# Three tiles of a gated layer computed together with fifteen block products for eighteen

**Profile.** The page is one execution under the profiler, slowest core; times in us unless marked ns, Lnnn a source line. Parts: engine busy times, 40 slices in busy tenths (PEclk is TensorE's granted clock), DMA queues, the critical chain, the costliest instruction groups (busy, mean ns, idle before and its releaser), DMA issues.

```text
span 890.2 us, 15753 instructions
## 1 busy us (share of the span) xinstructions
PE 882.3 (99%) x6265; PEld 721.0 (81%) x6265; DVE 456.9 (51%) x757; ACT 393.8 (44%) x786; POOL 318.8 (36%) x408
## 2 busy tenths in 40 slices
PE   8999999999999999999999999999999999999998
PEld 6788888888888887888888877888888888888887
DVE  7745345534462445243225455567566469456541
ACT  6645323332333332333323346556456566455541
POOL 4986325771687169417500003121012220111300
DMA  9653305541544243533460055342053520243000
GB/s 324 198 162 132 101 37 180 180 153 40 182 145 148 88 165 115 175 113 113 182 247 1 0 193 199 126 175 96 1 182 104 182 105 37 89 153 119 26 37 37
DMA packets 42962, 112.20 MB, mean 126 GB/s; under 512 B 3969, under 2 KB 15873, under 8 KB 42881
## 3 DMA queue, kind: packets, MB, share of 16 engines
q1 hardware_dynamic: 38480, 102.49, 33.8%
q10 hardware_dynamic: 4400, 8.65, 2.5%
HBM read 85.04 MB, written 26.08 MB: 125 GB/s over the span
## 4 chain that ended last, share of the span: by engine, by line
PE 97%; DVE 1%; ACT 1%; issue 1%; DMA 0%; DVEq 0%; ACTq 0%
PE up_ps L968 33%; PE acc_ps L1124 22%; PE acc_ps L982 17%; PE att_ps L1038 12%; PE up_ps L1038 7%; PE att_ps L860 2%; PE att_ps L923 1%; PE att_ps L928 1%; PE att_ps L892 1%; PE att_ps L909 1%; PE att_ps L917 1%; ACT A L1200 0%; DVE first_rk L1529 0%; DMA w_u_col<-in_w_u_pairs 0%; DVE first_A L1552 0%
## 5 line engine op out<-in xcount | busy, mean ns | idle before, releaser
L968 PE MATMUL up_ps<-x_cut,w_up 128*128 128x512 f32 x1296 | 307.5, 391 | 0.2 <-ACT x_cut L1213 0.2
L968 PEld LDWEIGHTS up_ps<-x_cut,w_up 128*128 128x128 f32 x1296 | 241.8, 188 | 53.0 <-issue 3.0
L827 POOL TENSOR_TENSOR g_cut<-tmp,g_cut 128x512 fp32r<-128x512 f32 x48 | 61.5, 1296 | 353.0 <-ACT g_cut L1414 353.0
L982 PE MATMUL acc_ps<-g_cut,w_down 128*128 128x512 f32 x648 | 157.7, 390 | 0.0
L982 PEld LDWEIGHTS acc_ps<-g_cut,w_down 128*128 128x128 f32 x648 | 121.3, 188 | 26.0 <-issue 0.6
L1722 DVE TENSOR_TENSOR tmp<-tmp,up_ps 128x512 f32<-128x512 f32 x72 | 49.5, 688 | 154.3 <-PE up_ps L968 154.2
L1271 ACT ACTIVATE g_cut<-tmp 128x512 fp32r<-128x512 f32 x72 | 45.5, 632 | 139.4 <-DVE tmp L1722 139.4
L1038 PE MATMUL att_ps<-x_forms_first,w_in_ring 128*128 128x512 f32 x360 | 95.9, 389 | 0.0
L1265 ACT ACTIVATE tmp<-up_ps 128x512 f32<-128x512 f32 x72 | 43.1, 598 | 109.1 <-PE up_ps L968 109.1
L1727 DVE SCALAR_TENSOR_TENSOR g_cut<-tmp,g_cut 128x512 fp32r<-128x512 f32 x72 | 57.4, 797 | 50.3 <-ACT g_cut L1271 50.3
L1124 PE MATMUL acc_ps<-g_cut,w_out_h 128*128 128x512 f32 x324 | 79.8, 389 | 0.0
(11 more groups left out here) (168 smaller groups left out, 1157.7 us busy)
## 6 DMA issues: line engine op xcount, KB each, us to landing
w_in_ring<-w_in_cut_kept SPq DMA_DIRECT2D x45, 640.0 KB, 3.9
nat<-in_natural SPq DMA_DIRECT2D x20, 704.0 KB, 7.2
rkT<-in_rk_turned SPq DMA_DIRECT2D x20, 512.0 KB, 3.8
w_in_cut_kept<-w_in_cut SPq DMA_DIRECT2D x15, 640.0 KB, 7.6
w_out_cut_kept<-w_out_cut SPq DMA_DIRECT2D x16, 384.0 KB, 6.8
layer_out_T<-stage ACTq DMA_DIRECT2D x6, 768.0 KB, 3.4
x_raws<-layer_out_T SPq DMA_DIRECT2D x6, 768.0 KB, 5.5
outT<-stage ACTq DMA_DIRECT2D x5, 768.0 KB, 3.4
```

Source lines behind the costliest of these rows:

```text
L827: nc.gpsimd.tensor_tensor(out=g_slot(k)[:, LO], in0=held(o), in1=g_slot(k)[:, HI].bitcast(F32), op=ALU.subtract).then_inc(s_low_early, 1)
L968: mm = pe.matmul(up_ps[:, m, :], w_up[i // PB][:, a, m, c, cols], x_cut[:, t % 2, b, c, :], start=(z == 0), stop=(z == len(order) - 1))
L982: mm = pe.matmul(acc_ps[:, j, :], w_down[:, a, i, j * P:(j + 1) * P], g_cut[:, (t * N1 + i) % GR, b, :], start=(i == 0 and z == 0), stop=( ...
```

**Old kernel.**

- time, median of 3 (range): 891.73 us (891.45 to 893.46)
- the profiled execution: time, span: 891.97 us, 890.2 us
- TensorE busy: 882.3 us, 99% of the span
- VectorE, ScalarE, GpSimd busy: 51%, 44%, 36%
- granted TensorE clock: 1.00 in every stretch
- chain that ended last: 97% TensorE
- largest group: x tiles with w_a, w_b: 1296 matmuls

**Computes.**

```python
def reference(r, k, v, w, u, moe_w_a, moe_w_b, moe_w_out, moe2_w_in, moe2_w_out):
    y = attn(r, k, v, w, u)      # linear attention, batch 4, 8 heads, 768 steps, head 48
    x = y.transpose(0, 2, 1, 3).reshape(3072, 384)
    h = (x @ w_a) * (x @ w_b)    # layer 1: 384 -> 1536, two matrices, gated
    x = h @ w_out                # 1536 -> 384
    h = x @ w_in                 # layer 2: 384 -> 2048
    g = h * clip(h + 3, 0, 6) / 6
    return g @ w_out2            # 2048 -> 384
```

**Patch.** Tiles 0 to 2 of layer 1 stay as they are. Tiles 3 to 5 are taken together in 12 units, one for each column of 128 features. With two matrices and three tiles, a unit makes its six results from 15 block products of sums of weight blocks with sums of token blocks, by the same identity as layer 2. The sums of weights of each unit are made on GpSimd, their high parts on ScalarE, the low parts of the first two chunks of five on GpSimd and that of the third on VectorE. The sums of tokens are made on VectorE near the end of the plain tiles. Tile 3's gated products go down in the next unit's gaps; those of tiles 4 and 5 are kept in memory and go down afterwards. Attention's later chunks now lie among the plain tiles (every 4.6 slots of nine matmuls, before every 7), and of layer 2's prepared weights ScalarE now makes the high parts that GpSimd made.

```diff
-PERIOD = 7
-PREP = (2, 5)
+PLAIN = 3
+CHUNK_SLOTS = (9, 15, 21, 27, 33) + tuple(33 + (23 * n + 2) // 5 for n in range(1, 16))
-G_SLOTS = 6
+G_SLOTS = 4
+P1_ORDER = (1, 3, 10, 2, 5, 9, 4, 14, 7, 6, 11, 12, 8, 15, 13)
+IN1_FORMS = ((1, 3, 2, 10, 5), (9, 14, 6, 7, 4), (11, 13, 12, 15, 8))
...
+        def in1_sums(pool, v):
+            raw = (in1_raw0, in1_raw1)[v % 2]
...
+            pool.wait_ge(s_in1_raw[v % 2], 16 * 2 * (v // 2 + 1))
+            if v > 0:
+                in1_ready(pool, 3 * v - 2)
+                in1_ready(pool, 3 * v - 1)
+            in1_step(plus(both(12), raw[:, :, 1], raw[:, :, 2]))
+            in1_step(minus(to(10), a(1), b(1)))
+            pool.wait_ge(s_in1_step, in1_chain[0])
+            in1_step(minus(to(1), to(12), a(0)))
+            in1_step(minus(to(6), a(2), b(0)))
+            pool.wait_ge(s_in1_step, in1_chain[0])
+            in1_step(minus(to(3), b(1), to(1)))
+            plus(to(2), to(1), b(0)).then_inc(s_in1_sum, 1)
+            in1_step(plus(to(7), a(2), b(1)))
+            minus(both(9), flat[:, 0:6:5], twice(b(0))).then_inc(s_in1_sum, 1)
+            minus(both(11), flat[:, 0:6:5], twice(a(2))).then_inc(s_in1_sum, 1)
+
+        def in1_low(pool, n):
+            pool.wait_ge(s_in1_high, n + 1)
+            nc.gpsimd.tensor_tensor(out=ring[:, n % RINGS, :, LO], in0=in1_sum[:, n % 3],
+                                    in1=ring[:, n % RINGS, :, HI].bitcast(F32), op=ALU.subtract).then_inc(s_in1_ready, 1)
+
+        def in1_last_low(dve, v):
+            n = 3 * v + 2
+            dve.wait_ge(s_in1_high, n + 1)
+            dve.tensor_tensor(out=ring[:, n % RINGS, :, LO], in0=in1_sum[:, 2],
+                              in1=ring[:, n % RINGS, :, HI].bitcast(F32), op=ALU.subtract).then_inc(s_in1_last, 1)
...
+        def pool_dense(pool):
+            in1_chain[0] = 0
+            in1_sums(pool, 0)
+            in1_low(pool, 0)
+            in1_low(pool, 1)
+            for v in range(N1):
+                if v + 1 < N1:
+                    in1_sums(pool, v + 1)
+                    in1_low(pool, 3 * v + 3)
+                    in1_low(pool, 3 * v + 4)
+                low_early(pool, 0, v)
...
         def tensor_layer1(pe):
-            for t in range(TILES):
+            for t in range(PLAIN):
...
+        def unit1(pe, v):
+            product1(pe, v, 1)
+            product1(pe, v, 3)
+            product1(pe, v, 10)
+            product1(pe, v, 2)
+            product1(pe, v, 5)
+            product1(pe, v, 9)
+            product1(pe, v, 4)
+            product1(pe, v, 14)
+            product1(pe, v, 7)
+            product1(pe, v, 6)
+            product1(pe, v, 11)
+            product1(pe, v, 12)
+            fill1(pe, v, 0)
+            product1(pe, v, 8)
+            fill1(pe, v, 1)
+            product1(pe, v, 15)
+            fill1(pe, v, 2)
+            product1(pe, v, 13)
+
+        def tensor_triple(pe):
+            for v in range(N1):
+                unit1(pe, v)
+            down2(pe, 0, N1 - 1)
+            for d, until in ((1, N1), (2, N1 - 3)):
+                for n in range(until):
+                    down2(pe, d, n)
...
+        def in1_high(act, n):
+            v, part = divmod(n, 3)
+            act.wait_ge(s_in1_sum, n + 1)
+            act.wait_ge(s_in1_single[part], 16 * (v + 1))
+            if n < RINGS:
+                act.wait_ge(s_y, CHUNKS)
+            else:
+                act.wait_ge(s_prod2, chunk_used(n - RINGS))
+            nc.scalar.activation(ring[:, n % RINGS, :, HI], in1_sum[:, part], ACT.Copy).then_inc(s_in1_high, 1)
...
+        def unit_act1(act, v):
+            copy_s1(act, v)
+            copy_s3(act, v)
+            if v == 0:
+                x1_high(act, 12)
+                x1_high(act, 13)
+            copy_s2(act, v)
+            if v == 0:
+                x1_high(act, 8)
+            copy_s9(act, v)
+            copy_s4(act, v)
+            if v + 1 < N1:
+                in1_high(act, 3 * v + 3)
+            copy_s6(act, v)
+            copy_result(act, v, "f")
+            if v + 1 < N1:
+                in1_high(act, 3 * v + 4)
+                in1_high(act, 3 * v + 5)
+            copy_s8(act, v)
+            copy_result(act, v, "a")
+            high2(act, 0, v)
+            copy_result(act, v, "b")
...
+        def scalar_triple(act):
+            for n in range(3):
+                in1_high(act, n)
+            for v in range(N1):
+                unit_act1(act, v)
+                if v == 0:
+                    evacuate1(act, PLAIN - 1)
+            for n in range(N1):
+                high2(act, 1, n)
...
+        def vector_triple(dve):
+            in1_last_low(dve, 0)
+            x1_low(dve, 12)
+            x1_low(dve, 13)
+            x1_sum(dve, "8 part")
+            x1_sum(dve, "8")
+            for v in range(N1):
+                sum_d_part(dve, v)
+                sum_b_part(dve, v)
+                if v == 0:
+                    x1_low(dve, 8)
+                sum_f(dve, v)
+                sum_a_part(dve, v)
+                merge(dve, v)
+                sum_c(dve, v)
+                sum_a(dve, v)
+                multiply(dve, v, "c")
+                sum_b(dve, v)
+                sum_d(dve, v)
+                multiply(dve, v, "a")
+                multiply(dve, v, "b")
+                if v + 1 < N1:
+                    in1_last_low(dve, v + 1)
...
```

More of the change, by code:

```diff
@@ L74 @@
             (21, 23), (23, 25), (25, 27), (27, 27))
+X1_STEPS = (14, 15, 1, 3, 2, 4, 5, 10, 9, 7, 6, 11, 12, 13, 8)
+X1_AT = {form: n for n, form in enumerate(X1_STEPS)}
+X1_SUMS = ("1", "2+2", "1-2", "4", "5", "7", "6", "11 part", "11", "12 part", "12", "8 part", "8")
+X1_EARLY = (("sum", "1"), ("low", 14), ("sum", "2+2"), ("low", 15), ("sum", "1-2"), ("sum", "4"), ("low", 1), ("low", 3),
+            ("sum", "5"), ("low", 2), ("low", 4), ("low", 5))
+X1_EARLY_SLOT = 86
+X1_LATE_SLOT = 103
+X1_LATE = ((("low", 10), ("sum", "7"), ("sum", "6"), ("low", 9)),
+           (("sum", "11 part"), ("low", 7), ("sum", "11"), ("low", 6)),
+           (("sum", "12 part"), ("low", 11), ("sum", "12")))
+X1_LATE_HIGH = ((10, 9), (7, 6), (11,))
 X_IN = dict(a=7, b=10, c=2, d=14, e=12, f=3)
@@ L300, in slot_d, with chunk_at, early_work, late_work @@
         def slot_d(i):
[L301 to L308, removed]
+            return slot_b(i + LAG) + 1 if i < N1 - LAG else 3 * N1 - (N1 - i)
+        def chunk_at(t, slot, after):
+            return next((B + n for n, at in enumerate(CHUNK_SLOTS) if at + after == 3 * N1 * t + slot), None)
+        def early_work(t, slot, ahead):
+            n = 3 * N1 * t + slot - X1_EARLY_SLOT + ahead
+            return X1_EARLY[n] if 0 <= n < len(X1_EARLY) else None
+        def late_work(t, slot, of):
+            n = 3 * N1 * t + slot - X1_LATE_SLOT
+            return of[n] if 0 <= n < len(of) else ()
+        def in2_event(t, slot, after):
+            q = chunk_at(t, slot, after)
+            return q - B - 3 if q is not None and 0 <= q - B - 3 < PER_PAIR else None
+        def out2_event(t, slot, after):
+            q = chunk_at(t, slot, after)
+            return q - B if q is not None and q - B < PER_PAIR else None
         def y_of(q):
@@ L361, in build, with bank @@
         BANKS = [att_ps[:, 0], att_ps[:, 1], up_ps[:, 1], att_ps[:, 2], up_ps[:, 0]]
-        def bank(u, role):
+        def bank(w, role):
             places = list(range(5))
-            for _ in range(u):
+            for _ in range(w):
                 l, r, x, y, z = places
@@ L588, in sync_fast @@
             load_rk(sp, B + 1)
-            for t in range(TILES - 1):
+            load_out2_raw(sp, 0)
+            load_out2_raw(sp, 1)
+            load_raw(sp, 0)
+            for t in range(PLAIN):
                 for slot in range(3 * N1):
@@ L625, in sync_general @@
             load_x1(sp, 1)
[L626 to L630, removed]
             load_out2_raw(sp, 0)
             load_out2_raw(sp, 1)
-            sp.wait_ge(s_w_cut, LAYER1)
             load_raw(sp, 0)
[L635 to L643, removed]
+            for t in range(PLAIN):
+                for slot in range(3 * N1):
+                    for m in pieces_at(slot) if t == 0 else ():
+                        if m + STAGES < LAYER1:
+                            load_piece(sp, m + STAGES)
+                    if t == 0 and slot == slot_b(N1 - 1):
+                        sp.wait_ge(s_x_cut, 2 * B)
+                        load_x1(sp, 2)
+                    if t == 1 and slot == 0:
+                        sp.wait_ge(s_w_cut, LAYER1)
+                        load_x1(sp, 3)
+                        load_x1(sp, 4)
+                    if (e := in2_event(t, slot, 2)) is not None:
+                        keep_in2(sp, e)
+                    if (e := out2_event(t, slot, 2)) is not None:
+                        keep_out2(sp, e)
+                        if e == PER_PAIR - 1:
+                            sp.wait_ge(s_okept, 16 * PER_PAIR)
```

(199 more changed lines are left out.)

860 lines of the change are left out of this document (500 added, 360 removed).

**Predicted.** TensorE was taken to bound the kernel, busy for all of its 50 us in layer 1 without attention. 891.7 us less 24.3 for matmuls removed plus 2.6 given back made 870.0 us, range 865.5 to 878.

**After the run.** Slower: a run takes 10.3% more time than it did.

The kernel after takes 983.95 us (median of 4 runs, 982.43 to 984.41), the kernel before 892.01 us in the same session: a ratio of 1.1025, 95% interval 1.1006 to 1.1044. That is 92 us slower, where 22 us faster was forecast.

What follows compares the result with a forecast made beforehand.

Steps and rivals of the forecast that it cites:

- The matmuls taken away: Layer 1, tiles 3 to 5: 108 fewer matmuls at 0.225 us each, 24.3 us saved, all on the path.
- GpSimd chain: Units of tiles 3 to 5: GpSimd's added sums and low parts, 10.3 us, closest to filling the 12.2 us available.
- a unit: Tiles 3 to 5, one column of 128 features: 54 matmuls on TensorE, 12.2 us, into which other engines' added work must fit.
- GpSimd's low parts of 640 columns: Units of tiles 3 to 5: two per unit, estimated from the 512-column row at 1.8 us each.
- The rival that was named: Tiles 3 to 5: GpSimd, through ScalarE's in-order high parts, stretches units to 14.8 us, costing 31 us, about 899 us; slower 0.06.
- Attention and the prepared weights, squeezed into three tiles: Plain tiles of layer 1: this work and its GpSimd work, packed closer, give back about 1 us.
- The start of unit 0: First of the 12 units of tiles 3 to 5: 2 to 4 us given back.
- this mechanism: Unit 0: ring's first chunk cut only after the last plain tile's ScalarE work, last three forms still being made; 2 to 4 us.
- the sum itself: Whole kernel: 891.7 - 24.3 + 2.6 = 870.0 us, with 2.6 us for everything given back.

**Why the prediction was wrong.**

**What held.** The matmuls taken away came off as forecast: 3536 of 512 columns became 3428, 108 x 0.2267 = 24.5 us. The units of tiles 3 to 5, whose GpSimd chain was named as the risk, ran without waits but for unit 0: a unit took 12.5 us (from 462.08 to 474.62 us in the trace) where 12.2 was forecast, and GpSimd's low parts of 640 columns 1.57 us where 1.8 was estimated. The rival that was named, every unit stretched by GpSimd's chain through ScalarE's queue, did not come about; in unit 0 alone that chain did hold TensorE up.

**The step that failed.** Attention and the prepared weights, squeezed into three tiles, were given about 1 us, with no row and no working behind it. They cost some 85 us: in the plain tiles TensorE idled some 58 us more than in the kernel before (53.2 us of all its waits, in 18 places, were for VectorE's scaling of the next chunk, 5.0 us for ScalarE's copies), and its matmuls there took some 27 us longer, most of it at the lower clock. Busy shares would not have shown it: VectorE was busy for about half of the time there. What counted was where a piece of work stands in the queue against the moment of its use. The diff had moved the scaling from three slots to one slot ahead (a slot is nine matmuls), behind the product and low part of the last column that TensorE had left. The own weight, begun one slot later than before, and the diagonals and the mask that follow it over two engines had a shorter distance to the next chunk.

**The main cause is this order, and it is shown.** With the scaling alone put back to three slots ahead the kernel took 950.5 us for 983.95. With own weight and diagonals also one slot earlier it took 909.6 us, and the waits of TensorE before attention's weights were 7.2 us for 53.2: order was worth 74 us of a loss of 92. The kernel before, its tiles and distances unchanged, took 916.9 us for 892.0 when its mask and scaling were queued as late. The strongest rival, that chunks 4.6 slots apart leave too little time whatever the order, fell with the kernel of 909.6 us: at the same distance TensorE was busy for 48 to 50 us in 50 over most of the plain tiles. The distance is not without effect: a wait for the late scaling was 1.5 us in the mean at 7 slots and 3.0 us at 4.6.

**The clock.** In the plain tiles of the kernel after, the granted clock was 0.86 and 0.83 in the mean of stretches in which TensorE idled for 10.8 and 12.5 us of 50, and 1.00 in one where it idled for 7.1 us in shorter pieces. It was 1.00 in the units from 450 us on, where TensorE did not idle, and in every stretch of the kernel before. With the order mended it was 1.00 up to 250 us, 0.93 in the 50 us after and 0.83 around the start of unit 0. The Trainium skill, "TensorE: Matmul & The Clock Gate", section "HAM oscillation — how this bites in real kernels", describes this for waits on a DMA that recur: the clock falls in the wait, and its return is paid anew each time. The trace agrees, for waits on VectorE, at some 30 of the 35 us by which matmuls were slower. The forecast had no term for it.

**The start of unit 0** was given 2 to 4 us and cost 14.2, beside a clock of 0.93 in the 50 us from 400 us on. The first 8.7 us went until GpSimd had the low part of the first chunk of weights, behind ScalarE's high parts, which stood behind forms that waited for VectorE's sums; this mechanism was named, its size was off. The other 5.5 us came by a path that was not named for this place, and the trace shows it:

```profile
401.37 0.38 SPq L655 DMA_DIRECT2D w_in_raw<-in_moe_w_a  x1
404.66 0.72 POOL L900 TENSOR_TENSOR w_in_sum<-w_in_raw 128x256 f32<-128x256 f32 x1 [10.74 <-DMA w_in_raw<-in_moe_w_b]
407.72 0.74 ACT L1533 ACTIVATE w_in_ring<-w_in_sum 128x640 fp32r<-128x640 f32 x1 [7.28 <-POOL w_in_sum L900]
408.36 0.58 ACT L1697 ACTIVATE tmp<-att_ps 128x512 f32<-128x512 f32 x1
408.97 1.30 DVE L2024 TENSOR_TENSOR att_ps<-att_ps,tmp 128x512 f32<-128x512 f32 x2 [6.43 <-ACT tmp L1697]
409.81 1.62 PE L1241 MATMUL att_ps<-x_forms_last,w_in_ring 128*128 128x512 f32 x3 [5.53 <-DVE att_ps L2024]
```

The weights of unit 1 are loaded only when the last low part of the token sums is done (401.3 us). GpSimd waits for them, ScalarE's high part waits for GpSimd, and the copy and the sum that TensorE needs in unit 0 stand behind that high part until 409.8 us. It is the named rival at work, once, started by a late load. No run tried the start of unit 0 alone.

**What else was not in the sum** is 9.4 us for places in memory, measured by aligning two buffers (974.6 us for 983.95). And the sum itself was added up short: 2 to 4 us and about 1 us are 3 to 5 us, where 2.6 was put in; that is at most 2.4 us of the error.

**What stays open.** The order-mended kernel is still 17.5 us behind the kernel before. By the distances of its matmuls it has the 24.5 us gained, against 19.8 us more of idle time (12.5 of it in unit 0), 12.1 us of slower matmuls around the lower clock and 10.4 us of unaligned buffers. If these two last parts could be had back together, the change would win by some 5 us, an estimate from these sums; that was not run.

**What to carry to other kernels.**

When a diff packs the same work into fewer tiles, busy shares of 50% say nothing of the waits: list for each piece that the bounding engine waits for how many slots ahead of its use it is queued, what stands before it in its engine's queue, and what chain over other engines must end first. A wait on a dense TensorE costs more than its length when the clock falls with it, so price waits by rows that show both: here 72 us more of idle time went with 35 us of slower matmuls. And look in a diff at what it does to the placing of buffers, not only to the work.

**What was not expected of the hardware.**

Matmuls were slower at full clock where a buffer had lost its place at a multiple of 512 bytes: those with weights from such a ring, and most of those with tokens from such a slot, started 229 to 241 ns apart for 226 to 227. With both buffers placed at multiples of 512 bytes again nearly all of them were 226 to 227 ns apart, and the kernel took 974.6 us for 983.95. In the downward products the slow ones came with each fourth block of nine, as often as that slot is read. The Trainium skill, "SBUF — State Buffer", section "Operand start alignment", allows a start at any multiple of the element size; the runs show what such a start can cost here. Which smaller multiple would do was not tried.

Waits of 1.5 us in the mean, in 14 places, left the mean clock of a kernel at 0.996, while waits of 3.0 us in 18 places of another went with 0.958.
